# Three waits of an attention and expert kernel: filler matmuls at more waits, one weight unit requested later, pooled sums of v split around two placements

**Profiler page.** The page is one execution under the profiler, slowest core; times in us unless marked ns, Lnnn a source line. Parts: engine busy times, 40 slices in busy tenths (PEclk is TensorE's granted clock), DMA queues, the critical chain, the costliest instruction groups (busy, mean ns, idle before and its releaser), DMA issues.

```text
span 473.5 us, 10038 instructions
## 1 busy us (share of the span) xinstructions
PE 444.9 (94%) x3380; PEld 408.9 (86%) x3381; DVE 280.8 (59%) x665; ACT 229.9 (49%) x631; POOL 137.3 (29%) x136
## 2 busy tenths in 40 slices
PE   8869799879979999999999999999999999999993
PEld 7657688777979999999999899889998899988982
DVE  7769666679202102101111699888888888888873
ACT  2756765642323332332233566565656655655541
POOL 9686413311000000000004356333352333433202
PEclk9979997899999999999999999999999999999999
DMA  9999997431688998986856233122141121321001
GB/s 183 202 197 150 169 358 269 177 134 69 227 309 285 361 307 264 363 280 226 296 152 206 64 81 77 24 86 81 44 156 45 60 73 45 96 105 44 1 0 66
DMA packets 72144, 74.97 MB, mean 158 GB/s; under 512 B 32817, under 2 KB 47921, under 8 KB 72113
## 3 DMA queue, kind: packets, MB, share of 16 engines
q1 hardware_dynamic: 70384, 69.84, 50.4%
q0 software_dynamic: 1728, 4.72, 2.6%
HBM read 65.11 MB, written 9.44 MB: 157 GB/s over the span
## 4 chain that ended last, share of the span: by engine, by line
PE 77%; DVE 8%; ACT 5%; DMA 4%; issue 3%; SPq 1%; another core or an unknown queue 1%; POOL 0%; POOLq 0%; ACTq 0%; DVEq 0%
PE ps L1174 73%; ACT pr L703 3%; DMA xg<-x_by_expert 2%; PE ps L1421 1%; DMA qk_tok<-in_q 1%; DMA x_by_expert<-x_sb,xslot 1%; DVE sme L935 1%; SPq L431 1%; PE ps L1302 1%; PE ps L1256 1%; DVE mx L928 1%; PE ps L1251 1%; DVE qdT L887 1%; DVE kdT L887 1%
## 5 line engine op out<-in xcount | busy, mean ns | idle before, releaser
L637 POOL TENSOR_TENSOR wiL<-raw,wiH 128x512 fp32r<-128x512 f32 x48 | 62.5, 1304 | 249.7 <-ACT wiH L686 146.4
L1174 PE MATMUL ps<-xe,raw 128*128 128x128 f32 (+2 forms) x512 | 70.3, 298 | 3.8 <-issue 2.8
L1174 PEld LDWEIGHTS ps<-xe,raw 128*128 128x128 f32 x512 | 68.8, 191 | 4.9 <-issue 3.5
L1174 PE MATMUL ps<-hid,raw 128*128 128x128 f32 (+2 forms) x512 | 70.9, 297 | 0.0
L1174 PEld LDWEIGHTS ps<-hid,raw 128*128 128x128 f32 x512 | 69.0, 191 | 0.0
L1174 PE MATMUL ps<-x2H,wiH 128*128 128x384 f32 x192 | 65.1, 339 | 0.3 <-DVE x2L L1080 0.3
L1174 PE MATMUL ps<-x2L,wiH 128*128 128x384 f32 x192 | 65.3, 340 | 0.0
L1174 PE MATMUL ps<-x2H,wiL 128*128 128x384 f32 x192 | 64.7, 337 | 0.0
L1174 PE MATMUL ps<-woH,gH 128*128 (+1 forms) x144 | 56.9, 395 | 2.5 <-DVE gL L1080 2.5
L1174 PE MATMUL ps<-woH,gL 128*128 (+1 forms) x144 | 57.2, 397 | 0.0
L1174 PE MATMUL ps<-woL,gH 128*128 (+1 forms) x144 | 56.7, 394 | 0.0
(11 more groups left out here) (140 smaller groups left out, 764.4 us busy)
## 6 DMA issues: line engine op xcount, KB each, us to landing
raw<-in_moe_w SPq DMA_DIRECT2D x32, 1024.0 KB, 6.7
raw<-in_moe_w_in SPq DMA_DIRECT2D x24, 512.0 KB
x_by_expert<-x_sb SPq DMA_DIRECT2D x1, 4608.0 KB, 15.6
xg<-x_by_expert SPq DMA_DIRECT2D x8, 512.0 KB, 3.7
wo_in<-in_moe_w_out SPq DMA_DIRECT2D x8, 512.0 KB
v<-in_v SPq DMA_DIRECT2D x4, 576.0 KB
qk_tok<-in_k SPq DMA_DIRECT2D x8, 256.0 KB, 5.1
qk_tok<-in_q SPq DMA_DIRECT2D x8, 256.0 KB, 5.0
```

The source lines that it names most:

```text
L637: nc.gpsimd.tensor_tensor(wiL[:, r, :, :], raw_wi_tile(r), wiH[:, r, :, :].bitcast(F32), ALU.subtract).then_inc(s_wil, 1)
L1174: return T.matmul(out_, a, b, start=start, stop=stop, skip_group_check=True)
```

**Old kernel.**

| what | value |
|---|---|
| median of 3 runs | 473.22 us (472.33 to 477.79) |
| profiled execution: own time, span | 475.62 us, 473.5 us |
| mean granted TensorE clock | 0.981 |
| PE busy | 444.9 us (94%) |
| PE weight load busy | 408.9 us (86%) |
| DVE busy | 280.8 us (59%) |
| ACT busy | 229.9 us (49%) |
| POOL busy | 137.3 us (29%) |
| q1 DMA (50.4% of 16 engines' span) | 69.84 MB |

**Reference program.**

```python
# attention: batch 2, heads 8, seq 576, head_dim 64
q_d, k_d, v_d = (a.reshape(B, H, S // 4, 4, D).mean(axis=3) for a in (q, k, v))
out_up = np.repeat(sm_attn(q_d, k_d, v_d), 4, axis=2)
mask = np.abs(pos[:, None] - pos[None, :]) < 4
scores = np.where(mask, scale * q @ k.T, -1e9)
x = out_up + softmax(scores) @ v                    # -> (1152, 512)
# experts: E = 8, d_ff 1024, capacity 288 tokens each
logits = x @ w_gate
expert_idx = np.argmax(logits, axis=1)
gate_w = softmax(logits)[np.arange(N), expert_idx]
y = np.maximum(disp[e] @ w1[e], 0) @ w2[e]          # disp[e]: the tokens of expert e, in order
x = gate_w * y                                      # back at the token's row
# feed-forward, d_ff 2048
h = x @ w_in
out = (h * np.tanh(softplus(h))) @ w_out
```

**Change tried.** Six things change. The load of unit 2 of expert e waits for the end of expert e-1's result (`s_y`), not for half of it (`s_w2u`), and is issued after the next expert's rows. GpSimd copies two of the pooled outputs between its third and its fourth sum of v, instead of after both. Fills are added at six places: 16 ahead of the wait for the third local step's probabilities, 16 ahead of the first pooled scores, 16 in the round after local step 4's scores, and 8 ahead of each of the last three transposes of x and ahead of the last logits. The loops of fills that are there already get shorter bodies (2 or 3 matmuls instead of 10, 8 or 6), and 14 unrolled fills become two rounds of 7. In `probs_t` the wait for the PSUM bank comes first.

```diff
--- before.py
+++ after.py
@@ -50,7 +50,8 @@
 
 
 WARM_LOADS, WARM_TILE, WARM_DOWN, WARM_LOCAL = 50, 14, 16, 12
-TURN_LOADS, TURN_DOWN, TURN_LOCAL = 10, 8, 6
+TURN_LOADS, TURN_DOWN, TURN_LOCAL, TURN_WAIT = 2, 2, 3, 4
+WARM_SUMS, WARM_NORM, WARM_PROBS, WARM_X = 16, 16, 16, 8
 
 
 K1 = DM // P
@@ -518,12 +519,12 @@
                 load_unit(e, 0)
                 sp.wait_ge(s_h, e * M1)
                 load_unit(e, 1)
-                sp.wait_ge(s_w2u, e)
-                load_unit(e, 2)
                 if not last:
                     sp.wait_ge(s_xet, (e + 1) * K1)
                     sp.wait_ge(s_xt3, e + 1)
                     load_x(e + 1)
+                sp.wait_ge(s_y, e * M2)
+                load_unit(e, 2)
                 sp.wait_ge(s_h, e * M1 + 1)
                 load_unit(e, 3)
                 load_wo(e)
@@ -611,10 +612,13 @@
             for i in range(2):
                 rep_rows(prT[OD_ROWS:P, i, :])
             pool.wait_ge(s_rep, 2 * KEPT + 4)
-            for j in range(KH, B * KH):
-                sum_v(j)
+            sum_v(KH)
+            pool.wait_ge(s_vd, KH + 1)
+            place_od(FIRST_DOWN[0])
+            place_od(FIRST_DOWN[0] + 1)
+            sum_v(KH + 1)
             pool.wait_ge(s_vd, B * KH)
-            for n in range(NS):
+            for n in range(FIRST_DOWN[0] + 2, NS):
                 if is_down(n):
                     place_od(n)
             pool.wait_ge(s_zf, 16)
@@ -1237,12 +1241,14 @@
 
             def probs_t(n):
                 down = STEPS[n][0] == "down"
+                if n >= 1:
+                    pe.wait_ge(s_ptc, n)
+                if n == HELD - 2:
+                    keep_warm_in_turns(6, WARM_NORM, TURN_WAIT)
                 if down:
                     pe.wait_ge(s_exp, n + 1)
                 else:
                     pe.wait_ge(s_nrm, sum(STEPS[m][0] == "local" for m in range(n + 1)))
-                if n >= 1:
-                    pe.wait_ge(s_ptc, n)
                 if down:
                     rows = QROWS[STEPS[n][2]]
                     for a in range(4):
@@ -1317,7 +1323,7 @@
                 transpose_k(t)
                 transpose_q(t)
                 if t == 0:
-                    keep_warm(0, WARM_TILE)
+                    keep_warm_in_turns(0, WARM_TILE, WARM_TILE // 2)
             pe.wait_ge(s_c16, 16)
             pe.wait_ge(s_edge, 1)
 
@@ -1363,6 +1369,8 @@
                         pe.wait_ge(s_rc, 2 * count_turn(n - 2) + 2)
                     if n >= 2:
                         pe.wait_ge(s_exp, n - 1)
+                    if n == FIRST_DOWN[0]:
+                        keep_warm_in_turns(2 * (n % 2), WARM_SUMS, TURN_WAIT)
                     if n in FIRST_DOWN:
                         pe.wait_ge(s_qd, HELD + 1 if n == FIRST_DOWN[0] else NT)
                     if turned(n - 1) == NT - 1:
@@ -1387,13 +1395,21 @@
                         pe.wait_ge(s_exp, n)
                     transpose_q(t)
                 if x_turn(n) is not None:
+                    if n >= NS:
+                        pe.wait_ge(s_exp, NS)
+                        keep_warm_in_turns(1, WARM_X, TURN_WAIT)
                     x_transpose(x_turn(n))
                 if NS <= n < ROUNDS - 2 and count_turn(n) is not None:
                     counts(n)
+                if n == local_step(HELD) + 1:
+                    pe.wait_ge(s_kTc, NT)
+                    keep_warm_in_turns(TB, WARM_PROBS, TURN_WAIT)
                 for m in attended(n):
                     if m == n - 2:
                         attend(m)
                 if x_turn(n) is not None:
+                    if n == ROUNDS - 2:
+                        keep_warm_in_turns(1, WARM_X, TURN_WAIT)
                     logits(x_turn(n))
                 if n == ROUNDS - 2:
                     early_rows()
```

**Estimate beforehand.** TensorE, 94% busy, was taken to carry the end of the kernel, with no engine full in attention. Gains of 2 + 0.5 + 1.5 less a cost of 1 gave 3 us less: 470.2 us, range 466.0 to 475.0.

**Outcome.** The edit cost 0.92% of the run time.

The changed kernel takes 478.32 us (median of 29 runs, 474.45 to 482.97). The kernel before takes 474.23 us (469.57 to 477.81, and one execution of 561.58), measured beside it. The ratio is 1.0092, with a 95% interval of 1.0067 to 1.0117: slower by 0.9%, where 3 us less was forecast. Medians in this text are over all executions, while ratios and their intervals leave out the slow ones, those over 1.5% above the fastest of their kernel. The profiled execution took 480.8 us, its span is 478.7 us, and its mean granted clock is 0.985 (0.981 before).

A forecast was written before the change was run, and what follows sets the result against it.

The forecast's parts named there:

- the shorter loop bodies, with the groups of eight fills at the late waits: Shorter filler loops and eight fills at each late wait, 0.64 us each time in waits of 0.3 to 0.7: cost about 1 us.
- unit 2 is no longer in flight: Experts, at 130.3 us before the first wide expert: part of TensorE's 2.51 us wait may go, 1.5 us counted.
- The strongest way to a slower kernel: Experts: unit 2, requested when the hidden layer begins, lands about 1 us late in most of seven; some 6 us more, 476.
- The fills ahead of the first fall of the clock: Attention, from 28.9 us: fills hold the clock, some 6 us of half-clock work become 3; VectorE takes part back, 2 us counted.
- The second fall, from 69.6 us: Attention: clock at 0.50 for about 7 us, no new fill just ahead; likely to stay, 0.5 us counted.
- The other order of sums and copies: GpSimd, pooled outputs and sums of v: the new order frees nothing that is waited for; no gain counted.

**Why the prediction was wrong.**

470.2 us was forecast (466.0 to 475.0), and 478.32 us was measured.

**The main cause.** The change made the kernel slower by two of its parts together. The 50 fills ahead of the first transposes were put into loop bodies of two, which lengthens them from 5.51 to 9.84 us, and unit 2 of the weights was requested so late that three of seven experts wait for it, 1.12, 0.39 and 1.56 us, 3.1 us in all. With both of these undone and all the rest of the change kept, the kernel took 473.92 us, 0.9977 of the kernel before (0.9934 to 1.0020), where the whole change took 1.0092 (1.0067 to 1.0117). Each part costs alone too, when the kernel before gets it and nothing else: the late unit 1.0091 (1.0055 to 1.0126), the short opening bodies 1.0152 (1.0073 to 1.0232). To undo only one of them in the changed kernel doesn't help by a measurable amount: 1.0079 (1.0045 to 1.0114) with bodies of ten put back, 1.0139 (1.0067 to 1.0211) with the unit early again.

**The step that failed most: the shorter loop bodies, with the groups of eight fills at the late waits, were to cost about 1 us.** The shorter bodies were counted as nearly free. One pass of two fills takes 0.38 us in the changed kernel, 0.13 of it for loading weights and 0.25 in which no weights are loaded; the passes of ten took 1.1 us each, 0.11 per fill. Nothing else runs on TensorE in the opening, and the first transposes stand behind the last fill, so 4.4 us went straight onto the path: they start at 10.93 us instead of 6.52 (6.07 to 7.51 in the five profiles with bodies of ten). In the changed kernel this went on to 84 us undiminished: the products with v of local tile 5, a late step of the attention, start at 83.8 us with the short bodies and at 79.0 with bodies of ten put back. Behind that it shrinks, to 2.7 us at the first expert and to 0.6 us by the ratios, as the clock fell for longer in the profile that was ahead. The groups of eight fills are not the cost: with unit 2 early in the changed kernel, where the clock doesn't fall there, the products with v of the last two tiles start 4.15 us apart, as in the kernel before, and from the last of them to the first expert it is 13.2 us (13.3 before). That the gap of 0.25 us is the loop's branch is a reading, as the engine waits there for nothing that the profile shows. The Trainium skill ("Advanced Engine Details and Errata", Control Flow Timing) gives about 51 ns for a branch and about 108 ns for a compare and branch; the gap measured here is wider than both together.

**A second cost of the same part, not seen at all.** With the short bodies the four transposes behind the fills take 1.09 us instead of 0.60, and the next 14 fills 1.65 us instead of 1.13. 1.09 us is the length that such transposes have where the granted clock reads 0.50 (1.11 us at 90.81 us), so TensorE was still at its lower rate: fills with such gaps between them had not raised the clock by 12 us, while fills in bodies of ten had by 6.5 us. The Trainium skill ("TensorE: Matmul & The Clock Gate", What's actually happening) has it that the slow rate is the default and activity lifts it; the durations here agree. So the opening lasted longer and did its work less well.

**That unit 2 is no longer in flight was to take 1.5 us off a wait of 2.51 us ahead of the first wide expert: failed.** The wait is 2.13 us in the profile after. It is 2.12 us with the late load alone and 3.03 with the late load and opening bodies of ten, 2.97 with the early load put back in the changed kernel, and 1.95 with both parts undone. These are not ordered by the load. The term was an argument from timing with no row that showed the cause. The chain of the changed kernel shows it: from 131.89 to 134.20 us the sequencer of TensorE's weight loads turns to the next pass of the loop over experts, reads the expert's token count and chooses its width, and no DMA is in it. Why the wait is 1.95 us in one profile and 3.41 in another, and why later turns of the loop cost nothing, stays open.

**The strongest way to a slower kernel had the right mechanism and was too large in size.** The forecast said that unit 2 might land about 1 us late in most of seven experts, 6 us in all. Measured: late in three of seven, by 1.12, 0.39 and 1.56 us. All three are in experts whose hidden layer is short (two of 7.31 us, with 128 columns, and one of 8.96, with 160). The two with 192 columns (10.6 us) have room, and so have the first and the last of the seven (160 columns, 9 us): the first begins its hidden layer 2.1 us later for the wait above, and the last has no next rows ahead of the load. The three loads take 7.8 to 8.2 us to land, issued behind the next rows and with unit 3 close behind. The weight given to it was wrong: this was put down as the tail of the range, but the landing time of 6.7 us was the median over loads in the kernel before, where unit 2 has no such rows ahead of it, and with the 0.6 us until the issue the sum was already 7.3 us, the whole hidden layer. Half of the 6 us belonged in the forecast itself, and the range ended at 475.0 us, below the 476 of this way.

**The fills ahead of the first fall of the clock, 2 us counted: right where they act, and the size at the end is uncertain.** With these two groups alone in the kernel before, the fall near 29 us is gone, the second pooled scores start 2.4 us sooner, and 0.8 us of that is left at 64 us. The ratio is 0.994 (0.990 to 0.998), 2.8 us less, though the medians of all runs are only 1.2 us apart. The granted clock from 20 to 40 us is 0.94 to 1.00 in the five profiles with these fills and 0.83 to 0.91 in the three without. In the profile of the changed kernel the fall is not gone but later and shorter (about 37.6 to 41 us), and the pooled scores still meet it.

**The second fall, from 69.6 us, was to stay, with 0.5 us counted: wrong in this profile.** It is gone in the changed kernel, which is what brings it level with the kernel before at 84 us in spite of the late start: it is 4.3 us behind until 69 us, 2.1 at 74.8 and 0.45 at 83.8. It is gone too with the short opening bodies alone, without any new fills, so the fills aren't shown to be the cause. But a longer one comes from about 88.5 to 99 us: from 84 to 104 us the granted clock averages 0.74 against 0.91, and from local tile 5 to the first expert it takes 32.9 us against 30.5. With unit 2 early in the changed kernel the profile shows no fall in this stretch, and the same work takes 29.2 us with the same late fills. So the falls move from one profile to the next, and the fills at the late waits don't cost the 2.4 us.

**The other order of sums and copies was to free nothing that is waited for: not settled.** No run isolates it. With both costly parts undone, GpSimd's first two copies end at 49.4 us and TensorE waits 0.22 us at local tile 0, for VectorE; with the old order and the two groups of fills it waits 0.81 us there for the copies. So some tenths of a microsecond may be freed once the attention runs ahead.

**How it adds up.** A fit of time against mean clock over the runs of all these kernels (2.8 us for each 0.01 of clock; worked out, not measured) puts the changed kernel at 475.5 us at full clock and the kernel before at 466.7 and 467.8 in two sessions, some 8.3 us apart. About 5.5 us of that go with the two parts undone together (470.0). The rest stays with the new fills, the shorter bodies of the other loops and the split sums, which no run takes apart. The mean clock rose from 0.980 to 0.991, which gives back 3 us. That makes 5 us, where 4.1 were measured, and the two sessions of the kernel before differ by as much. Not settled: undoing one part at a time takes off only 1.5 and 2.7 us by this fit, while the short opening bodies alone, from few runs, cost the kernel before 7.9. How the opening's delay and the later falls of the clock act on each other isn't known.

**What to carry to other kernels.**

Filler matmuls belong in long loop bodies where they stand on the path: in bodies of two, 50 of them took 9.84 us instead of 5.51, and TensorE was still at its lower rate behind them. Each costly part alone made the kernel slower, and undoing one of them changed little, so undo them together before you call a part harmless. For a load that is moved later, add up the delay until its issue, what is queued ahead of it and its landing time, and compare this with the shortest stage that must cover it, not with the average one. Before a wait is counted as a gain, look at what fills it: one that was put down to a load was the work of a sequencer at the turn of a loop. A clock held up at one place shows its worth only over many runs, since the falls move; take it from the mean clock of the runs beside the time.

**What the runs showed of the hardware.**

- A loop pass of two 160-column bf16 matmuls takes 0.38 us on TensorE, with 0.25 us between the weight loads of one pass and the next. 50 such matmuls take 9.84 or 9.85 us in three profiles; in passes of ten they take 5.06 to 6.49 us in five.
- The first turn of the loop over experts, the read of a token count and the choice of a width hold TensorE's weight loads up for 2.3 us (131.89 to 134.20 us of the changed kernel), with no DMA in the chain.
- The granted clock of a profile isn't borne out by the durations in the opening: it reads 1.00 from 8 to 12 us in the changed kernel, where four transposes took 1.09 us that take 0.60 at 14.14 us:

```profile
8.00:12.00 4.00, 4.00 (x21) 2.02 (x20) 0.00 (x0) 0.00 (x0) 3.88 (x3) 1.00 0.65 114
```

- Where the clock falls differs between executions of nearly the same kernel: from 84 to 104 us the granted clock is 0.74 in the changed kernel, 0.69 with opening bodies of ten, 1.00 with unit 2 early and 0.96 with both. These are single profiles. Time followed the mean clock with 2.8 us for each 0.01.
